# Attention value products: two passes over P with the high and low parts of V side by side, instead of three passes

## The edit

V of each head is stored as one 128-column tile, high part in columns 0 to 63 and low part in columns 64 to 127. One pass of P high and one of P low then give, in rows 0 to 63 of O, P by V high, and in rows 64 to 127, P by V low (with P low by V low in it, which was left out before). The two halves have to be added: ScalarE copies the lower half of O to SBUF (`low_part`), and VectorE adds it to the upper half into `summed`. O is now used by one head at a time, so this happens once per head, at step 2 of a later head, and the next head's product waits for it. The multiplication by `norm` then reads `summed`; in stage A it is done by GpSimd, in stage C still by VectorE. The zero-filling of the V tiles is gone.

```diff
-    Vhi = [sb(f"Vhi{i}", [P, NT, 2, P], F32R) for i in range(2)]
-    Vlo = [sb(f"Vlo{i}", [P, NT, 2, P], F32R) for i in range(2)]
+    Vhl = [sb(f"Vhl{i}", [P, NT, 2, P], F32R) for i in range(2)]
+    summed = [sb(f"summed{i}", [P, S], F32) for i in range(2)]
+    low_part = sb("low_part", [D, S], F32)
...
+            dst = [Vhl[u][:, :, :, 0:D], Vhl[u][:, :, :, D:P]]
...
+            def scale_rows(pair, par, c, less, d):
+                pool.wait_ge(phA.o_done, at(2, 2, pair))
...
+                pool.tensor_tensor(xTv[:, bass.ds(pair, 1), :], summed[par][:, :].rearrange("p (a n) -> p a n", a=1),
+                                   norm[:, :].rearrange("p (a n) -> p a n", a=1), ALU.mult).then_inc(phA.scaled, 1)
...
-                if h == 0 and exists(d, g - 1):
-
-                    pe.wait_ge(ph.o_done, at(g // 2, 2, d))
+                if exists(d, g - 1):
+
+                    pe.wait_ge(ph.o_done, at(g, 4, d))
...
-                    last = product(pe, dst, (Vhi[u][:, j, h, :], Vlo[u][:, j, h, :]), p, h == 0 and j == 0,
-                                   h == 1 and final)
+                    pe.matmul(O[:, b, cols], Vhl[u][:, j, h, :], p_hi, start=j == 0, stop=False)
+                    last = pe.matmul(O[:, b, cols], Vhl[u][:, j, h, :], p_lo, start=False, stop=final)
...
             act_exp(act, ph, c, d, NT * g + i)
+            if i == SCALE_STEP and exists(d, u - 1):
+                act_low_part(act, ph, d, g - 2)
...
+        def act_low_part(act, ph, d, g):
+            act.wait_ge(ph.pv_done, at(g + 1, 4, d))
...
+            act.activation(low_part[:, :], outputs()[D:P, :], ACT.Copy).then_inc(ph.o_low, 1)
...
+        def dve_add(dve, ph, d, g):
+            h, par = g % 2, (g // 2) % 2
...
+            dve.wait_ge(ph.o_low, at(g + 1, 4, d))
+            dve.tensor_tensor(summed[par][h * D:(h + 1) * D, :], outputs()[0:D, :], low_part[:, :], ALU.add)\
+               .then_inc(ph.o_done, 1)
...
-                        if (h, i) == (1, SCALE_STEP) and exists(d, u - 1):
-                            n = at(u - 1, 2, d)
-                            rb = next(z for y_, z in phA.plan[kind] if y_ == ("RB", 1 - u))
-                            dve_scale(dve, phA, d, u - 1, (rb, d), xT[:, bass.ds(at(0, S, n), S)])
+                        if i == SCALE_STEP and exists(d, u - 1):
+                            dve_add(dve, phA, d, g - 2)
```

More of the change, by code:

```diff
@@ L271, in attention_moe_experts_kernel @@
         burst_set = sem("burst_set")
-        consts, held, sel_made, v_zero = sem("consts"), sem("held"), sem("sel_made"), sem("v_zero")
+        consts, held, sel_made = sem("consts"), sem("held"), sem("sel_made")
         s_in, cum_step, cum_stored = sem("s_in"), sem("cum_step"), sem("cum_stored")
@@ L300, in attention_sems @@
             ph.o_done = sem(f"o_done{tag}")
+            ph.o_low = sem(f"o_low{tag}")
+            ph.scaled = sem(f"scaled{tag}")
             return ph
@@ L594, in split_v @@
                 pool.wait_ge(ph.pv_done, at(-2, 2, pair))
-            dst = [t[u][:, :, :, :].rearrange("p t h c -> p t (h c)").rearrange("p t (a c) -> p t a c", c=D)[:, :, 0:4:3, :]
-                   for t in (Vhi, Vlo)]
+            dst = [Vhl[u][:, :, :, 0:D], Vhl[u][:, :, :, D:P]]
             hold(pool)
@@ L626, in attention_constants @@
                     cut_qk(pool, 1, 0, 128, None)
-                for u in range(2):
-                    pool.memset(Vlo[u][:, :, :, :].bitcast(F32), 0.0)
-                    pool.memset(Vhi[u][:, :, :, :].bitcast(F32), 0.0).then_inc(v_zero, 1)
                 pool.memset(sel[:, :, :].bitcast(F32), 0.0).then_inc(sel_made, 1)
@@ L652, in _ @@
             attention_constants(0)
-            pool.wait_ge(v_zero, 2)
             def values_a(d, kind):
@@ L666, in values_a @@
                                at(c.end - less * phA.per, phA.per, d))
+                    if exists(d, u - 2):
+                        part, less = ("middle", 1) if u == 0 else (kind, 0)
+                        scale_rows(at(u - 2, 2, d), u, units(phA, part, ("RB", u))[0], less, d)
+            def scale_rows(pair, par, c, less, d):
+                pool.wait_ge(phA.o_done, at(2, 2, pair))
+                pool.wait_ge(phA.freed[c.bank], at(c.read - less * phA.per_bank[c.bank], phA.per_bank[c.bank], d))
+                hold(pool)
+                pool.tensor_tensor(xTv[:, bass.ds(pair, 1), :], summed[par][:, :].rearrange("p (a n) -> p a n", a=1),
+                                   norm[:, :].rearrange("p (a n) -> p a n", a=1), ALU.mult).then_inc(phA.scaled, 1)
             bodies(pool, phA, values_a)
+            scale_rows(2 * BODIES_A - 2, 0, units(phA, "last", ("RB", 0))[0], 0, BODIES_A - 1)
+            scale_rows(2 * BODIES_A - 1, 1, phA.plan["flush"][0][1], 0, 0)
             pool.memset(U3hi[:, :, :].bitcast(F32), 0.0)
@@ L707, in _ @@
             last.then_inc(c_consts, 1)
-            pool.wait_ge(v_zero, 4)
             def values_c(d, kind):
@@ L793, in pe_pv @@
                         continue
-                    dst = O[:, b, 512 + lo_ - hi:512] if b == 0 else O[:, b, lo_ - lo:hi - lo]
-                    p = tuple(t[h][:, j * KSTEP + lo_:j * KSTEP + hi] for t in (PThi, PTlo))
+                    cols = slice(512 + lo_ - hi, 512) if b == 0 else slice(lo_ - lo, hi - lo)
+                    p_hi, p_lo = (t[h][:, j * KSTEP + lo_:j * KSTEP + hi] for t in (PThi, PTlo))
                     final = j == 0 if b == 0 else j == NT - 1
-                    last = product(pe, dst, (Vhi[u][:, j, h, :], Vlo[u][:, j, h, :]), p, h == 0 and j == 0,
-                                   h == 1 and final)
+                    pe.matmul(O[:, b, cols], Vhl[u][:, j, h, :], p_hi, start=j == 0, stop=False)
+                    last = pe.matmul(O[:, b, cols], Vhl[u][:, j, h, :], p_lo, start=False, stop=final)
             if NT - 1 in tiles:
@@ L1099, in act_factor_rows, with act_broadcast @@
             act.activation(invT[:, :], factor_rows[0:64, :], ACT.Copy).then_inc(ph.invT_hi, 1)
-        def act_broadcast(act, ph, c, d):
+        def act_broadcast(act, ph, c, d, pair):
             wait_filled(act, ph, c, d)
+            if pair is not None:
+                act.wait_ge(ph.scaled, pair)
             act.activation(two(norm[:, :]), slot_view(c), ACT.Copy).then_inc(ph.freed[c.bank], 1)
@@ L1112, in act_step, with outputs @@
             act_exp(act, ph, c, d, NT * g + i)
+            if i == SCALE_STEP and exists(d, u - 1):
+                act_low_part(act, ph, d, g - 2)
+        def outputs():
+            return O[:, :, :].rearrange("p b n -> p (b n)")[:, 512 - TAIL:512 - TAIL + S]
+        def act_low_part(act, ph, d, g):
+            act.wait_ge(ph.pv_done, at(g + 1, 4, d))
+            if exists(d, g - 1):
+                act.wait_ge(ph.o_done, at(g, 4, d))
+            act.activation(low_part[:, :], outputs()[D:P, :], ACT.Copy).then_inc(ph.o_low, 1)
         def act_flush(act, ph):
@@ L1117, in act_flush @@
                 act_pt(act, ph, d, m)
+            for g in (-2, -1):
+                act_low_part(act, ph, d, g)
             act_factor_rows(act, ph, 20 * d + 1)
-            act_broadcast(act, ph, ph.plan["flush"][0][1], 0)
+            act_broadcast(act, ph, ph.plan["flush"][0][1], 0, 2 * d - 1)
         BY_DVE = {("K", 1), ("K", 2), ("Q", 1)}
@@ L1148, in body_a @@
                     elif x[0] == "RB":
-                        act_broadcast(act, phA, c, d)
+                        act_broadcast(act, phA, c, d, at(-x[1], 2, d) if exists(d, -x[1]) else None)
                     else:
@@ L1262, in scaled @@
             def scaled(d, u, count):
-                act.wait_ge(phC.o_done, count)
+                act.wait_ge(phC.scaled, count)
                 act.activation(yhi[u][:, 0:S], y[:, :], ACT.Copy).then_inc(y_hi, 1)
@@ L1299, in body_c @@
                     elif x[0] == "RB":
-                        act_broadcast(act, phC, c, d)
+                        act_broadcast(act, phC, c, d, at(-x[1], 2, d) if exists(d, -x[1]) else None)
                     else:
@@ L1368, in dve_factor_rows, with dve_scale @@
                .then_inc(ph.invT_lo, 1)
-        def dve_scale(dve, ph, d, pair, norm_at, dst):
-            dve.wait_ge(ph.pv_done, at(2 * pair + 2, 4, d))
+        def dve_add(dve, ph, d, g):
+            h, par = g % 2, (g // 2) % 2
+            if h == 0 and exists(d, g // 2 - 2):
+                dve.wait_ge(ph.scaled, at(g // 2 - 1, 2, d))
+            dve.wait_ge(ph.o_low, at(g + 1, 4, d))
+            dve.tensor_tensor(summed[par][h * D:(h + 1) * D, :], outputs()[0:D, :], low_part[:, :], ALU.add)\
+               .then_inc(ph.o_done, 1)
+        def dve_scale(dve, ph, d, pair, norm_at):
+            dve.wait_ge(ph.o_done, at(2 * pair + 2, 4, d))
             wait_slot_read(dve, ph, *norm_at)
-            rows = O[:, :, :].rearrange("p b n -> p (b n)")[:, 512 - TAIL:512 - TAIL + S]
-            dve.tensor_tensor(dst, rows, norm[:, :], ALU.mult).then_inc(ph.o_done, 1)
```

(12 more changed lines are left out.)

## The computation

```python
# stage A: attention, 32 heads = 16 pairs
cum = np.cumsum(np.maximum(s, 0.0), axis=-1)
scores = q @ k.T / sqrt(64) + np.minimum(-(cum[:, None] - cum[None, :]), 0.0)   # causal
attn = exp(scores - max); attn = attn / (sum(attn) + 1e-9)
x = attn @ v
# stage B: token mixing and feed-forward
u = x + (x.T @ U @ V).T
x = u + relu(u @ w_ch1) @ w_ch2
# stage C: 4 experts x 4 batches = 16 heads = 8 pairs
a_e = softmax(scale * (x @ wq[e]) @ (x @ wk[e]).T)        # causal
out += gate(x)[e] * (a_e @ (x @ wv[e])) @ wo[e]           # top 2 of 4 experts
```

## The kernel as it stood

| what | value |
|---|---|
| time, median of 3 runs | 1090.18 us (1089.03 to 1090.92) |
| the profiled execution | 1086.85 us, span 1085.0 us |
| TensorE matmul busy | 982.9 us, 91% of the span |
| VectorE busy | 489.0 us, 45% |
| ScalarE busy | 439.4 us, 40% |
| GpSimd busy | 160.2 us, 15% |
| chain that ended last | TensorE 76%, VectorE 12%, issue 8%, ScalarE 2% |
| stretch 100 to 300 us (stage A): TensorE, VectorE, ScalarE busy | 185.00, 128.06, 124.21 us of 200 |
| stretch 860 to 1085 us (stage C): the same | 187.84, 120.37, 116.23 us of 225 |

### Its profile

One profiled execution on the slowest core, in us unless ns is written; L12 is line 12 of the kernel. 1 busy time (PEld: TensorE's weight loads), 2 busy tenths in 40 slices (PEclk: granted clock), 3 DMA queues, 4 the chain that ended last, 5 costly groups with the idle time before them and its releaser, 6 DMA issues.

```text
span 1085.0 us, 20106 instructions
## 1 busy us (share of the span) xinstructions
PE 982.9 (91%) x6812; PEld 891.8 (82%) x6812; DVE 489.0 (45%) x1320; ACT 439.4 (40%) x1148; POOL 160.2 (15%) x151
## 2 busy tenths in 40 slices
PE   3799999999998899999999999999987888889886
PEld 2577777777777699999999999999986877778775
DVE  2466666666665865212212121212155565564652
ACT  1466666666654544111111111111145456454563
POOL 5424233242340000000000000000051102020000
PEclk7899999999998999999999999999987999999998
DMA  4643444434410135100000000000001010101111
GB/s 109 151 120 86 107 117 102 117 85 109 120 55 2 39 119 155 40 1 1 1 2 1 0 0 0 0 0 0 0 1 44 1 44 31 37 22 43 44 43 45
DMA packets 91298, 54.08 MB, mean 50 GB/s; under 512 B 68048, under 2 KB 76240, under 8 KB 91248
## 3 DMA queue, kind: packets, MB, share of 16 engines
q1 hardware_dynamic: 91248, 53.43, 18.8%
HBM read 34.46 MB, written 4.79 MB: 36 GB/s over the span
## 4 chain that ended last, share of the span: by engine, by line
PE 76%; DVE 12%; issue 8%; ACT 2%; DMA 1%; DVEq 1%; SPq 0%; ACTq 0%
PE slot L732 9%; PE slot L734 9%; PE slot L733 9%; PE ptp L732 7%; PE ptp L734 6%; PE ptp L733 6%; PE ptp L775 6%; PE slot L755 4%; PE O L732 4%; PE O L733 3%; PE O L734 3%; PE slot L756 3%; PE slot L857 2%; PE slot L826 2%; DVE biased L1330 2%
## 5 line engine op out<-in xcount | busy, mean ns | idle before, releaser
L1078 ACT ACTIVATE Pb<-biased,row_min 128x128 f32<-128x128 f32 (+4 forms) x240 | 145.1, 605 | 168.8 <-DVE row_min L1330 168.5
L1504 DVE SCALAR_TENSOR_TENSOR hlo<-ptp,hhi 128x288 fp32r<-128x288 f32 x128 | 58.4, 457 | 282.8 <-ACT hhi L1208 282.8
L1208 ACT ACTIVATE hhi<-ptp 128x288 fp32r<-128x288 f32 x128 | 52.5, 410 | 313.5 <-PE ptp L734 313.5
L732 PE MATMUL slot<-hhi,w2hi 128*128 128x288 f32 x512 | 151.1, 295 | 0.5 <-DVE hlo L1504 0.5
L732 PE MATMUL ptp<-uhi,w1hi 128*128 128x288 f32 x512 | 151.6, 296 | 0.0
L733 PE MATMUL ptp<-ulo,w1hi 128*128 128x288 f32 x512 | 151.4, 296 | 0.0
L734 PE MATMUL slot<-hhi,w2lo 128*128 128x288 f32 x512 | 150.9, 295 | 0.0
L733 PE MATMUL slot<-hlo,w2hi 128*128 128x288 f32 x512 | 150.9, 295 | 0.0
L734 PE MATMUL ptp<-uhi,w1lo 128*128 128x288 f32 x512 | 150.8, 294 | 0.0
L775 PE MATMUL ptp<-identf,Pb 128*128 128x128 f32 (+1 forms) x720 | 114.4, 268 | 30.2 <-issue 28.0
L1330 DVE CUSTOM_DVE_ANT_0 biased<-slot,ncum 128x128 f32<-128x128 f32 (+4 forms) x160 | 86.5, 541 | 112.0 <-PE slot L759 107.2
(11 more groups left out here) (157 smaller groups left out, 1864.8 us busy)
## 6 DMA issues: line engine op xcount, KB each, us to landing
KX<-QK SPq DMA_DIRECT2D x48, 288.0 KB, 3.9
ncum<-neg_cum SPq DMA_DIRECT2D x32, 288.0 KB, 3.7
qkn<-in_q SPq DMA_DIRECT2D x32, 128.0 KB, 2.5
qkn<-in_k SPq DMA_DIRECT2D x32, 128.0 KB, 2.3
vn<-in_v SPq DMA_DIRECT2D x32, 128.0 KB, 2.7
w1raw<-in_moe_w_ch SPq DMA_DIRECT2D x16, 256.0 KB, 2.8
w2raw<-in_moe_w_ch SPq DMA_DIRECT2D x16, 256.0 KB, 3.0
out<-osb SPq DMA_DIRECT2D x16, 256.0 KB, 2.0
```

Source lines behind the costliest of these rows:

```text
L732: pe.matmul(out_ap, a[0], b[0], start=first, stop=False)
L1078: act.activation(Pb[i][0:w, 0:n], biased[0:w, m % 2, 0:n], ACT.Exp, bias=row_min[0:w, m % 10:m % 10 + 1], scale=-1.0, accum_out=row_sum[u] ...
L1208: act.activation(hhi[f % 2][:, :], hidden_bank(f), ACT.Relu).then_inc(h_hi, 1)
L1504: dve.scalar_tensor_tensor(out=hlo[f % 2][:, :], in0=hidden_bank(f), scalar=0.0, in1=hhi[f % 2][:, :], op0=ALU.max, op1=ALU.subtract).then ...
```

## Forecast, written ahead of the run

The prediction took TensorE's in-order queue, 92% busy in a stage A stretch, as the bound. From 1090 us it added 13 (stage A), subtracted 6 (stage C) and added 4 (flushes): 1101 us, range 1074 to 1118 us.

## Timing with the edit

Run time went up by 8.9%.

The changed kernel takes 1185.15 us (median of 4 runs, 1184.42 to 1189.34), against 1089.61 us for the kernel before on the same chip: a ratio of 1.0892, with a 95% interval of 1.0856 to 1.0928. That is slower, as forecast, but by 96 us where 11 us were forecast, and far outside the range.

What follows compares the result with a forecast made beforehand.

Steps and rivals of the forecast that it cites:

- the sign: Whole kernel: slower than before, chance 0.72, against faster 0.23 and same 0.05.
- The wait on O: Stage A, value product: starts 1.1 us later in head 1 and 1.65 us later in head 0, +2.75 us per pair.
- The saving: Third pass removed from the value product: about 0.9 us per head, 1.8 us per pair, 43 us over 48 heads.
- GpSimd has room for the scaling: Multiplication by `norm` moved to GpSimd: it has room for this work; no time was added for it.
- +4 us for the ends of both stages: The two flushes: they gain serial copies and adds, +4 us.
- Stage C was to gain 6 us: Stage C: projections in three of four heads cover most of the reading of O, so the saving wins, some 6 us.

## Looking back

### Why the prediction had the sign right and the size wrong

The main cause of the 96 us: ScalarE's new copy of O stands behind an exponential, TensorE waits for it and for VectorE's add (1.3 us per head in stage A, 1.1 us in stage C), and this costs twice, by the wait itself and by TensorE's granted clock, which falls to half after many of these waits. Moving the copy ahead of the exponential, with every instruction kept, brought the time from 1.089 to 1.020 times that of the kernel before, some 75 us of the 96 us.

- **The wait on O was predicted rightly.** The prediction built it from the exponential, a copy of 0.63 us and an add of 0.75 us behind each other, and put the product of head 0 2.3 us behind the exponential's start. It was 2.22 us (240.18 to 242.40 us), with a copy of 0.65 us and an add of 0.75 us, and 2.21 us in head 1. From this the prediction took 2.75 us more of waits per pair in stage A.
- **The clock was left out, and this is the step that failed first of all.** The prediction priced the waits as if TensorE ran at the level of before. In the changed kernel the granted clock of stage A is 0.84 against 1.00: after a wait of 1.31 us and one of 0.65 us it once went from 1.00 to 0.50 and stayed there for 20 us. With idle matmuls filling the wait in stage A, and the wait itself as long as ever, the clock of the stretch 100 to 300 us was 1.00 and stage A was 36 us shorter: half of its 71 us of loss.
- **The saving was sized about twice too large in stage A, and was nothing in stage C.** The prediction took 1.8 us per pair for the third pass, "all of it on the path", because TensorE was 92% busy and stood in the chain. With only the third pass left out of the kernel before, the period of a pair fell by 0.93 us (19.52 to 18.59 us) and the whole kernel by 7 us of the 43 us counted. TensorE then waited longer for VectorE's cast of Q/K: its weight loads 7.5 us instead of 3.5 us in 200 us, and its matmuls 5.7 us, where no such wait of theirs was listed before.
- **With these two in place the sum closes for a pair.** The forecast 2.75 us of waits less the measured 0.93 us of saving are 1.8 us per pair; with the clock held up the period rose by 1.64 us (19.52 to 21.16 us). Over 16 pairs this is 26 us; stage A lost 35 us with the clock up, and the other 9 us are at its end (next point).
- **The end of stage A was underpriced.** "GpSimd has room for the scaling" held inside the loop, where GpSimd takes 1.41 us for it and TensorE never waits for it. It did not hold at the end: GpSimd prepares the constants of stage B behind its last scaling, where that preparation used to run under stage A, and TensorE stands for 8.9 us instead of 1.7 us. From the last pair's transpose of the factors to the first transpose of stage B it is 11.9 us (407.48 to 419.33 us) instead of 3.6 us (344.32 to 347.90 us), so 8 us more, where the prediction had +4 us for the ends of both stages. This is read from the traces and was not tested by a run.
- **Stage C was to gain 6 us and lost 24 us.** Projections between the steps were to cover the reading of O in three of four heads. They did not: TensorE's matmuls waited for the add in 15 of 16 heads, 17.0 us together, where they had waited 2.1 us for O before. The granted clock is 0.84 there, against 0.93 before. Even the third pass left out alone gained nothing in stage C (291.4 against 291.5 us), at a clock of 0.86: TensorE was busy for 3.5 us longer with 89 matmuls fewer. With the copy ahead of the exponential these waits fell to 5.6 us and stage C took 302.7 us, so the order of ScalarE's queue explains 13 us of the 24 us; how the rest splits between clock (0.85 there), VectorE's load and waits was not settled.
- **The load of the added instructions was not priced, and it was small in stage A.** With the copy moved and every instruction kept, a pair takes 19.15 us, less than the 19.48 us of the kernel before, and 0.55 us more than that kernel with its third pass left out (18.60 us). The 22 us that this order still lies over the kernel before are net of the saving: 5 us in stage A (some 9 us lost at its end, 3.5 us gained before it), 4 us in stage B, 11 us in stage C.

### What to carry to other kernels

A result that TensorE must have read before it can go on is priced by its whole chain through the other engines' queues, the instruction that happens to stand ahead of it included; put the reader ahead of that instruction first. A wait of TensorE in a loop that was dense before can have a second price, the clock: look in the granted clock of the windows behind each wait, and test it with idle matmuls into a bank that nobody holds. Work taken off the engine with the highest busy share pays only until the next engine's wait, so a 92% busy share is no licence to count all of it; leaving the work out alone shows what it is worth. Work handed to an engine with room can still be late at a stage's end: look at what stands behind it in that engine's queue.

### What the runs showed of the hardware

- In the changed kernel one wait of 1.1 to 1.4 us per head, about every 12 us, and in one head of each pair one of up to 0.7 us behind it, went with a mean granted clock of 0.84 in stage A. With the long wait filled by idle matmuls, or cut to 0.4 us at most by the moved copy, the clock was 1.00 in the middle of the stage (100 to 300 us), with the waits of up to 0.7 us still there. In the 2 us windows looked at, the clock stood at 1.00 or 0.50, with values between only where it changed.
- Fewer matmuls went with a lower clock: in stage C the kernel before ran at 0.93 and without its third pass at 0.86, and over the whole program it was 0.959 to 0.974 in nine runs against 0.943 to 0.955 in six. With a third pass put back into the changed kernel stage A's clock was 0.90 instead of 0.84.
- Stage B, which no kernel here changed, took 445.6 to 446.8 us in four kernels (before, the third pass put back, and the two with idle matmuls) and 449.7 to 452.5 us in the three others. The former moved 29 or 30 packets on the instruction queue, the latter 46 or 47, and had 3.5 to 3.9 us of "issue" idle before the feed-forward matmuls where it was looked at. The two lines are from the changed kernel and from the one with the third pass put back. That the extra loading of instructions makes the difference was not tested.

```profile
q8 instruction: 47, 0.77, 0.3%
```

```profile
q8 instruction: 30, 0.49, 0.2%
```
